# Three-stage kernel (gated attention, two feed-forwards): both tiles' sums copied in the same step at the end of a pass

**Trace summary.** One profiled execution on the slowest core, in us unless ns is written; L12 is line 12 of the kernel. 1 busy time (PEld: TensorE's weight loads), 2 busy tenths in 40 slices (PEclk: granted clock), 3 DMA queues, 4 the chain that ended last, 5 costly groups with the idle time before them and its releaser, 6 DMA issues.

```text
span 1000.2 us, 14354 instructions
## 1 busy us (share of the span) xinstructions
PE 986.4 (99%) x4925; PEld 822.7 (82%) x4925; DVE 536.7 (54%) x767; ACT 521.7 (52%) x894; POOL 130.7 (13%) x150
## 2 busy tenths in 40 slices
PE   8999999999999999999999999999999999999998
PEld 7899898888878888878888888888888888888886
DVE  8999986767767777678777322222222222222222
ACT  5666677778888888888777222221311111321122
POOL 2323326000000000045444300000000000000000
PEclk9999999999999999999999999999999999999999
DMA  7666631000000000011111100000100000100001
GB/s 243 193 202 216 196 111 56 9 1 1 1 1 0 0 0 0 0 32 47 50 49 51 34 1 1 1 1 1 64 0 0 0 0 0 64 1 0 1 1 64
DMA packets 36492, 42.27 MB, mean 42 GB/s; under 512 B 2912, under 2 KB 24928, under 8 KB 36448
## 3 DMA queue, kind: packets, MB, share of 16 engines
q1 hardware_dynamic: 36304, 41.43, 13.3%
q10 hardware_dynamic: 144, 0.26, 0.1%
HBM read 36.96 MB, written 4.72 MB: 42 GB/s over the span
## 4 chain that ended last, share of the span: by engine, by line
PE 85%; DVE 8%; issue 4%; ACT 2%; DVEq 1%; DMA 0%; ACTq 0%
PE banks L915 28%; PE banks L917 27%; PE banks L916 27%; DVE suffix L710 3%; DVE prefix L727 3%; PE banks L961 1%; PE banks L946 1%; DVE probs L744 1%; DVE sets L688 0%; DVE kb L720 0%; PE banks L966 0%; DVE state L758 0%; ACT sets L447 0%; ACT sets L440 0%; DMA xb<-f_dram 0%
## 5 line engine op out<-in xcount | busy, mean ns | idle before, releaser
L915 PE MATMUL banks<-xhi,whi 128*128 (+1 forms) x720 | 282.9, 393 | 0.0
L917 PE MATMUL banks<-xhi,wlo 128*128 (+1 forms) x720 | 281.8, 391 | 0.0
L916 PE MATMUL banks<-xlo,whi 128*128 (+1 forms) x720 | 280.6, 390 | 0.0
L915 PE MATMUL banks<-ghi,whi 128*128 128x512 f32 x504 | 199.2, 395 | 1.4 <-DVE xraw L859 1.3
L917 PE MATMUL banks<-ghi,wlo 128*128 128x512 f32 x504 | 197.8, 392 | 0.0
L916 PE MATMUL banks<-glo,whi 128*128 128x512 f32 x504 | 196.6, 390 | 0.0
L875 DVE TENSOR_TENSOR prod<-prod,banks 128x512 f32<-128x512 f32 x72 | 49.5, 688 | 236.6 <-PE banks L917 235.9
L917 PEld LDWEIGHTS banks<-xhi,wlo 128*128 128x128 f32 x720 | 135.2, 188 | 30.4
L916 PEld LDWEIGHTS banks<-xlo,whi 128*128 128x128 f32 x720 | 135.3, 188 | 29.6
L915 PEld LDWEIGHTS banks<-xhi,whi 128*128 128x128 f32 x720 | 135.2, 188 | 28.4
L605 ACT ACTIVATE ghi<-prod 128x512 fp32r<-128x512 f32 x72 | 45.5, 632 | 203.1 <-PE banks L917 124.7
(11 more groups left out here) (77 smaller groups left out, 977.3 us busy)
## 6 DMA issues: line engine op xcount, KB each, us to landing
xb<-f_dram SPq DMA_DIRECT2D x24, 256.0 KB, 3.1
kb<-k_dram SPq DMA_DIRECT2D x24, 256.0 KB, 3.4
qb<-q_dram SPq DMA_DIRECT2D x24, 256.0 KB, 3.7
raw<-w_out_dram SPq DMA_DIRECT2D x28, 192.0 KB, 2.4
vb<-v_dram SPq DMA_DIRECT2D x24, 192.0 KB, 2.4
out_dram<-rows_out SPq DMA_DIRECT2D x13, 256.0 KB, 2.2
raw<-w_in_dram SPq DMA_DIRECT2D x16, 192.0 KB, 2.7
raw<-w_gate_dram SPq DMA_DIRECT2D x12, 192.0 KB, 2.5
```

The lines of the kernel that those rows point to most:

```text
L915: pe.matmul(ps, hi, xh, start=first, stop=False)
L916: pe.matmul(ps, hi, xl, start=False, stop=False)
L917: return pe.matmul(ps, lo, xh, start=False, stop=last)
```

**Starting point.**

| what | value |
|---|---|
| time, median of 3 | 1002.49 us (1002.46 to 1004.06) |
| the profiled execution, its own time | 1002.34 us |
| its span in the profile | 1000.2 us |
| TensorE (PE), matmuls busy | 986.4 us, 99% of the span |
| TensorE weight loads (PEld) | 822.7 us, 82% |
| VectorE (DVE) | 536.7 us, 54% |
| ScalarE (ACT) | 521.7 us, 52% |
| GpSimd (POOL) | 130.7 us, 13% |
| granted TensorE clock over the span | 1.00 |

**Reference program.**

```python
# attention: B, H, S, D = 4, 8, 768, 48
for t in range(S):
    state = f[:, :, t, :, None] * state + einsum('bhd,bhe->bhde', k[:, :, t], v[:, :, t])
    y[:, :, t] = einsum('bhd,bhde->bhe', q[:, :, t], state)
x = y, reshaped to 3072 tokens x 384

# first feed-forward: w_in 384 x 2048, w_out 2048 x 384
h = x @ w_in
g = h * tanh(log1p(exp(h)))
x = g @ w_out

# second feed-forward: w_gate, w_val 384 x 1536, w_out 1536 x 384
out = (sigmoid(x @ w_gate) * (x @ w_val)) @ w_out
```

**Modification.** In the programs of ScalarE and VectorE, the step in which the copies are made is altered. Before, unit 30's sums were copied three steps later, in step 1 of the next pass, and unit 31's three steps later too, in step 2. Now both are copied in step 1, unit 30's first, then unit 31's, and step 2 has no copies. TensorE's program, the copies themselves and their number are the same.

```diff
@@ ScalarE, mish @@
                 for lag, do in ((0, start), (0, angle), (1, high), (0, square), (0, shifted)):
                     if at := lag_b(p, i, lag):
                         do(*at)
-                if (at := lag_b(p, i, LOOK + 1)) and at[1] >= N1 - TP:
-                    sums_rows(*at)
+                if i % 2 == 1:
+                    for lag in (LOOK + 1, LOOK):
+                        if (at := lag_b(p, i, lag)) and at[1] >= N1 - TP:
+                            sums_rows(*at)
```

**Outcome.** The edit hardly moved the run time (-0.21%).

The changed kernel takes 1000.72 us (median of 16 runs, 999.95 to 1001.3) against 1002.44 us before (median of 16, 1001.92 to 1004.14). The ratio is 0.9979, 95% interval 0.9972 to 0.9986: 1.7 us less. The profiled execution spans 998.4 us, against 1000.2.

The account below looks back on a forecast made before the run. The prediction took TensorE to bound the kernel and to stay busy to the end. Two stops of 0.91 us vanish: 1002.5 - 1.8 = 1000.7 us, with a range of 1000.2 to 1001.6.

Parts of the forecast that it names:

- the copy behind unit 3's work too: Start of second pass: VectorE's copy for bank 1 starts at 295.31, behind unit 2's and unit 3's work.
- its sum: Over the second and third pass: a 0.91 us stop twice, 1.8 us, taken from 1002.5 us to give 1000.7 us.
- 0.91 us from the distance of the starts of matmuls: From 294.56 to 296.39: four steps take 1.83 us, 0.92 us undisturbed, so each stop loses 0.91 us.
- the 0.6 us that the waits list: TensorE's stop ahead of bank 1: the listed wait, 0.6 us, is less than the 0.91 us loss.
- no gain at the end of the last pass: End of last pass: nothing stands between the two copies on either engine, so nothing moves there.
- VectorE's copy alone: First feed-forward, second and third pass: TensorE's first product for tile 1 stops for VectorE's copy, twice in all.
- delay unit 1's low part by at most 1.06 us: ScalarE's two copies ahead of unit 2: low part ends at 294.29 instead of 293.23, in time for 294.56.
- strongest way to the other side: Unit 2's later start eats 0.3 us slack; TensorE waits 2 x 1.06 us, giving 1002.8 us; chance of slower 0.04.
- The chance of more than 0.2%: Whole kernel: chance 0.22 of faster by over 0.2%, against 0.74 of within 0.2%.

**Why the prediction was right.**

**The main cause.** Before, TensorE stopped for 0.91 us at the start of the second and of the third pass, because VectorE copied bank 1 of tile 1 only behind its work on unit 2, though the sums had been complete for seven microseconds; the change brings that copy forward by four microseconds and both stops vanish. From the first matmul of unit 2's hidden block to the first of unit 4's it was 9.19 us in either pass and is 8.27 now. Twice 0.92 is the 1.8 us by which the spans differ (1000.2 and 998.4); the times differ by 1.7 (1002.44 and 1000.72 us, ratio 0.9979, interval 0.9972 to 0.9986). The prediction had the copy behind unit 3's work too; in the trace of before VectorE copies at 295.31 and begins unit 3 at 295.92, behind the copy. Nothing in its sum hangs on that.

**The price of a stop, by starts.** The prediction took 0.91 us from the distance of the starts of matmuls, and not the 0.6 us that the waits list. That was right: by the listed waits the gain would have been 1.3 us. An end of a matmul in the profile reaches past the start of its successor (0.39 us long, 0.23 us apart), so the listed idle time begins too late, and the first matmul behind a stop takes 0.34 us to its successor instead of 0.23.

**Which passes.** The prediction had no gain at the end of the last pass, as nothing stands between the two copies there. With the copies put into one step behind the last pass alone the kernel took 1002.82 us, against 1002.35 beside it (ratio 1.0006, interval 0.9997 to 1.0015), and the two stops stood as before.

**Which engine.** It named VectorE's copy alone as what TensorE waits for. With only VectorE's copy moved the kernel took 1000.37 us, the whole gain; with only ScalarE's moved it took 1003.30 us, 0.95 us more than before, because ScalarE then starts the next unit later and VectorE's copy, still behind that unit, came 0.54 us later. With no copy moved, but TensorE taking bank 1 last of the three, it took 1001.20 us.

**The price of the copies ahead of unit 2.** The prediction let them delay unit 1's low part by at most 1.06 us and found that in time. They delayed it by 0.53 us: two further copies take ScalarE 0.98 us (2.04 for 1.06), of which 0.33 us fall into time in which it had stood idle, and another 0.13 us overlap, since unit 2's first instruction starts at 291.14, ahead of the listed end of the copies at 291.27; 0.52 us are left. The judgement held, but the room behind it was described with less care than it needed: TensorE started 0.25 us behind the end of that low part where it had to wait for it, so the room was 1.08 us (294.56 less 0.25 less 293.23) and a delay of 1.06 us would have been in time by 0.02 us only. Behind the change 0.55 us of room are left. With idle work on ScalarE that starts unit 2 0.73 us later each pass lost 0.30 us; with 2.62 us it lost 2.18 us in one pass, both what exceeds the room and 0.11 us of restart. In the other pass the clock fell as well, and 3.76 us were lost. The prediction's strongest way to the other side, a wait as long as the two copies, could not have come from them: what a delay costs is what lies past the room.

**The chance of more than 0.2%.** The forecast of 1000.7 us lay at 0.18% of gain, just inside the bound, and the ratio, 0.21%, lies just outside it, with an interval on both sides. On which side of 0.2% the kernel falls is not settled by these runs.

**What to carry to other kernels.**

When TensorE stops for a copy, ask first where in its engine's program the copy stands: here the sums lay complete for seven microseconds while the copy queued behind the next unit's work. Moving it forward took the stop away at no cost, because what it delayed, by 0.53 us, had 1.08 us of room. Price the stop by the distance of the starts around it, and price what is put ahead by the room of the next thing that TensorE wants, handover included. Move the copy on the engine that is waited for: the same move on its neighbour alone made the kernel 0.95 us slower.

**What the runs showed of the hardware.**

- **A stop can cost more than itself, by the clock.** With the copies of tile 1 made a step later, TensorE stood for 3.24 us in one pass and 3.25 us in the other, as listed. In the first the granted clock fell to 0.50, the level of 1.2 GHz, 0.4 us after the restart, in the second while TensorE still stood, 0.8 us ahead of the restart; matmuls of 512 columns stood 0.43 us apart for 0.23. It came back to 1.00 within four microseconds of the restart in the first and some six in the second, where TensorE's matmuls ran without a stop. The clock and the restarts took 1.35 us in the first case. After stops of 0.63 us in the kernel before it stayed at 1.00. The Trainium skill, TensorE: Matmul & The Clock Gate, in "Part 1: The HAM clock gate", says that the throttled state is the default and that activity releases it, and in "Wait — 56ns, not 53.3ns?" gives 426.7 ns from start to start for 512 columns in the cold state. The fall behind a stop, the rise under work and the 0.43 us agree. The warm spacing there is 215.7 ns; the 0.23 us here are some 6% more.
- **The same stop, with and without a fall.** With idle work on ScalarE that starts unit 2 2.62 us later, TensorE's stop lists 1.80 us in either pass. After the first the granted clock stayed at 1.00, and after the second it fell for some three microseconds (0.57 over the four microseconds from 433.00), which cost about 1.6 us more ((2.96 + 0.80) - 2.18). What made the difference is not shown.
- **Handovers differ.** TensorE started 0.06 us behind the end of VectorE's copy out of a bank (295.99 and 296.05 before; 298.35 and 298.41 with TensorE taking bank 1 last), but 0.25 us behind the end of VectorE's low part (294.39 and 294.64 with one idle copy on ScalarE; 296.92 and 297.17 with four). In TensorE's program the wait for the low part stands ahead of a further wait, for the bank; whether that is the cause was not tried.
